# Low parts of the first tokens on VectorE, and another order and queue for the third pair's loads

**Profile.** The page is one execution under the profiler, slowest core; times in us unless marked ns, Lnnn a source line. Parts: engine busy times, 40 slices in busy tenths (PEclk is TensorE's granted clock), DMA queues, the critical chain, the costliest instruction groups (busy, mean ns, idle before and its releaser), DMA issues.

```text
span 813.7 us, 10651 instructions
## 1 busy us (share of the span) xinstructions
PE 797.3 (98%) x4015; PEld 687.0 (84%) x4015; DVE 375.0 (46%) x620; ACT 392.8 (48%) x636; POOL 245.8 (30%) x252
## 2 busy tenths in 40 slices
PE   7899999999989999999999999999999999999997
PEld 6899999999978888888888888888888888888886
DVE  6788888888774212131212221225433543344333
ACT  4789988988985423131112132334434333343332
POOL 4567767766885543000000034332100000000000
PEclk9999999999999999999999999999999999999999
DMA  7895586475301422000000022320000100010001
GB/s 150 181 192 114 129 173 138 86 152 120 102 1 40 149 86 89 1 1 0 1 1 1 0 78 81 101 77 27 1 0 1 53 1 0 1 52 0 1 1 52
DMA packets 62002, 49.51 MB, mean 61 GB/s; under 512 B 28592, under 2 KB 51840, under 8 KB 61824
## 3 DMA queue, kind: packets, MB, share of 16 engines
q1 hardware_dynamic: 61792, 48.83, 24.7%
q10 hardware_dynamic: 160, 0.00, 0.0%
HBM read 27.27 MB, written 3.15 MB: 37 GB/s over the span
## 4 chain that ended last, share of the span: by engine, by line
PE 88%; DVE 4%; ACT 3%; issue 2%; POOL 1%; DMA 1%; SPq 0%; ACTq 0%; POOLq 0%
PE ps L572 17%; PE ps L573 17%; PE ps L574 17%; PE ps L548 6%; PE ps L696 5%; PE ps L697 5%; PE ps L698 5%; PE ps L565 3%; PE ps L566 3%; PE ps L536 3%; PE ps L539 3%; DVE probs L955 1%; PE ps L499 1%; ACT body L736 1%; DVE body L966 1%
## 5 line engine op out<-in xcount | busy, mean ns | idle before, releaser
L572 PE MATMUL ps<-xh,arena 128*128 128x512 f32 x480 | 186.8, 389 | 0.0
L574 PE MATMUL ps<-xh,arena 128*128 128x512 f32 x480 | 186.8, 389 | 0.0
L573 PE MATMUL ps<-xl,arena 128*128 128x512 f32 x480 | 186.8, 389 | 0.0
L419 POOL TENSOR_TENSOR arena<-stage,arena 128x1024 fp32r<-128x1024 f32 (+1 forms) x26 | 73.4, 2832 | 253.2 <-ACT arena L766 253.0
L1016 DVE TENSOR_TENSOR gate<-ps,gate 128x512 f32<-128x512 f32 x36 | 24.9, 692 | 200.6 <-ACT gate L824 200.6
L966 DVE TENSOR_TENSOR body<-ps,body 128x768 fp32r<-128x768 f32 x96 | 91.6, 956 | 34.6 <-ACT body L736 33.5
L824 ACT ACTIVATE gate<-ps 128x512 f32<-128x512 f32 x36 | 21.5, 598 | 175.7 <-PE ps L574 175.7
L574 PEld LDWEIGHTS ps<-xh,arena 128*128 128x128 f32 x480 | 90.1, 188 | 18.7
L573 PEld LDWEIGHTS ps<-xl,arena 128*128 128x128 f32 x480 | 90.1, 188 | 18.6
L572 PEld LDWEIGHTS ps<-xh,arena 128*128 128x128 f32 x480 | 90.1, 188 | 18.7
L412 POOL TENSOR_SCALAR probs<-probs,small 128x768 f32<-128x768 f32 x96 | 86.3, 908 | 27.1 <-DVE small L960 24.4
(11 more groups left out here) (95 smaller groups left out, 1193.1 us busy)
## 6 DMA issues: line engine op xcount, KB each, us to landing
stage<-in_moe_w_out_dram SPq DMA_DIRECT2D x28, 256.0 KB, 3.4
body<-qh SPq DMA_DIRECT2D x15, 384.0 KB, 5.3
body<-kh SPq DMA_DIRECT2D x28, 192.0 KB, 5.2
stage<-in_moe_w_in_dram SPq DMA_DIRECT2D x16, 256.0 KB, 2.9
qn<-in_q_dram SPq DMA_DIRECT2D x16, 192.0 KB, 4.6
kn<-in_k_dram SPq DMA_DIRECT2D x16, 192.0 KB, 5.9
body<-ql SPq DMA_DIRECT2D x16, 192.0 KB, 5.6
vn<-in_v_dram SPq DMA_DIRECT2D x16, 192.0 KB, 2.5
```

What stands on the lines that cost most here:

```text
L572: pe.matmul(dst, wh, ah, start=start, stop=False)
L573: pe.matmul(dst, wh, al, start=False, stop=False)
L574: return pe.matmul(dst, wl, ah, start=False, stop=stop)
```

**Old kernel.**

| what | before |
|---|---|
| median of 3 runs | 814.59 us (814.48 to 816.78) |
| profiled execution: its own time | 815.85 us |
| span of the profiled execution | 813.7 us, mean granted clock 0.998 |
| PE busy | 797.3 us (98%) |
| DVE, ACT, POOL busy | 375.0, 392.8, 245.8 us |
| DMA moved | 49.51 MB, mean 61 GB/s |
| one DVE TENSOR_TENSOR of 128x512 (line 1016) | 692 ns |
| idle time of ACT ahead of step 6's high part, waiting for PE, at 26.2 us | 0.41 us |

**Task.**

```python
q_bits = (np.einsum('bhsd,dk->bhsk', q, proj) > 0)       # k_bits alike; bucket = bits as a number
mask = q_bucket[:, :, :, None] == k_bucket[:, :, None, :]
scores = np.where(mask, scale * np.matmul(q, k.transpose(0, 1, 3, 2)), -1e9)
attn = np.exp(scores - max); attn = attn / (attn.sum(-1) + 1e-9)
x = (attn @ v)                                            # to 1536 tokens x 512
x = (sigmoid(x @ w_gate) * (x @ w_val)) @ w_out           # 512 -> 1536 -> 512
h = x @ w_in                                              # 512 -> 2048
out = np.where(h >= 1, h, np.where(h <= -1, 0, (h + 1) ** 2 / 4)) @ w_out2
```

**Change tried.** Four operations (`low_x0`, each making a 128x512 part of xl) move from GpSimd's list, steps 5 to 8 of the last pair, to VectorE's, steps 4 to 7. The third pair's queries are no longer loaded by SyncE during the placing of the second pair, but by two DMAs that ScalarE issues after the exponential of step 5. The third pair's keys are loaded by SyncE after the four code DMAs of the second pair's first head, and before the four of its second head; they stood ahead of all eight.

```diff
             for i in range(1, NP):
                 place_q(i, (0, 1))
-                if i + 1 < NP:
+                if 1 < i < NP - 1:
                     load_q(i + 1)
                 place_k(i, (0, 1))
-                if i + 1 < NP:
+                if i == 1:
+                    place_codes(i, (0,))
                     load_k(i + 1)
-                place_codes(i, (0, 1))
+                    place_codes(i, (1,))
+                else:
+                    if i + 1 < NP:
+                        load_k(i + 1)
+                    place_codes(i, (0, 1))
                 load_v(2 * i)
...
@@ gpsimd
-            def low_x0(c):
-                pool.wait_ge(xh_ready, c // 2 + 1)
-                last = pool.tensor_tensor(xl[:, c:c + 1, :], group_x(0, c, 1), xh[:, c:c + 1, :].bitcast(F32),
-                                          ALU.subtract)
-                if c % 2:
-                    last.then_inc(xl_ready, 1)
...
-                if i == NP - 1 and 5 <= u < 5 + KT:
-                    low_x0(u - 5)
...
@@ scalar
                 exponential(g)
+                if g == 5:
+                    act.wait_ge(q_turned, 2)
+                    for xx in range(2):
+                        act.dma_start(qn[:, :, xx, :], qv[4 + xx]).then_inc(q_in, 16)
...
@@ vector
+            def low_x0(c):
+                dve.wait_ge(xh_ready, c // 2 + 1)
+                last = dve.tensor_tensor(xl[:, c:c + 1, :], group_x(0, c, 1), xh[:, c:c + 1, :].bitcast(F32),
+                                         ALU.subtract)
+                if c % 2:
+                    last.then_inc(xl_ready, 1)
...
                 if g >= LAG:
                     low_probs(g - LAG)
+                if i == NP - 1 and 4 <= u < 4 + KT:
+                    low_x0(u - 4)
```

**Effect.** Change in run time: -0.5%.

The changed kernel took 811.75 us (median of 8 runs, 810.89 to 812.65); the kernel before took 815.23 us in the same comparison (814.18 to 816.81). The ratio is 0.995, with a 95% interval of 0.9937 to 0.9962: 3.5 us faster. The profiled execution took 811.8 us, with a span of 809.8 us (before: 815.85 and 813.7).

What follows compares the result with a forecast made beforehand. TensorE, busy for 98% of the span, was taken to bound nearly all of the kernel. The terms 3.6 - 1.2 + 1.0 gave about 3.4 us less, 811.2 us, with 809.6 to 814.7 us expected.

Steps and rivals of the forecast that it cites:

- The second pair waits for the codes of its first head: Start of second pair: codes start about 2.9 us earlier, so the 1.92 us wait and low clock vanish, 3.6 us.
- Taking the queries off SyncE helps: Before the second pair: the third pair's queries, 1.59 us of SyncE's issuing, no longer stand ahead of the first head's codes.
- An issue costs ScalarE its own time: ScalarE issuing the queries takes about 1.6 us in its order, with 0.4 us slack: up to 1.2 us back.
- The low clock costs 1.7 us: Behind the second pair's first pause: four microseconds at clock 0.62 and 0.53 cost 1.7 us, and should vanish.
- The low parts on VectorE give about 1 us net: End of attention: GpSimd's sums start about 1.6 us sooner, VectorE's extra work gives back half to one microsecond.
- The strongest way to the other side: Second pair's wait and low clock stay, ScalarE's issues cost 1.6 us, VectorE's work 2.8 us: about 817 us; slower 0.10.

Runs made afterwards that it cites:

- a third kernel: Changed kernel with the third pair's queries back on SyncE and the low parts earlier, in VectorE's gaps in steps 2 and 3: 810.89 us (0.9943).
- the first pause filled: Kernel before, plus 12 transposes of the identity ahead of the second pair's first scores: 815.3 us against 814.53 (1.0005).

**Why the prediction of 811.2 us was right.**

The main cause: TensorE had two pauses in its attention steps, 1.92 us ahead of the second pair of heads and 2.42 us ahead of the last scores. The change cuts the first to 0.61 us and removes the second, and with them goes the low clock that such pauses bring in many runs. Measured were 811.75 us against 815.23 us, 3.5 us less, where 811.2 us and 3.4 us less than 814.59 were forecast.

The sum holds, but its parts do not, so its closeness is partly luck. The forecast gave 2.4 us to the first pause (3.6 for it and its low clock, less 1.2 for ScalarE's issues) and 1.0 us to the second. By the medians of the parts run alone, it is the other way round. With both loads moved and the low parts left on GpSimd the kernel took 813.8 us against 815.4, 1.6 us less; with the low parts alone moved to VectorE it took 812.8 us, 2.6 us less. The two add up to 4.1 us, not 3.5; their intervals (0.3 to 2.8 us and 1.8 to 4.6 us) are wide enough for that.

- **The second pair waits for the codes of its first head, behind the DMAs ahead of them, and moving the keys behind these codes ends that wait: right.** The codes are four small DMAs. In all seven profiles with a pause there, the last of them landed 0.09 us before TensorE's start, and the last copy for that head 1.7 to 3.9 us before it. With only the keys moved, the pause of 1.92 us was gone altogether. That the codes would be issued 2.9 us earlier was right too (2.76 us). What failed is that the wait should vanish in the changed kernel: 0.61 us stayed, because the codes took 8.4 us from first issue to last landing, against 7.0 us before and 4.4 us with only the keys moved.
- **Taking the queries off SyncE helps: wrong.** The forecast counted SyncE's 1.6 us of issue time as time won. With the queries alone moved to ScalarE's queue the kernel took 817.0 us against 815.4, no gain and perhaps a loss, with a pause of 2.29 us. What counted was the load on the DMA engines, which are busy all the time there. The keys' copies took 7.4 us from issue to landing in the changed kernel and 5.4 before. Between 26 and 31 us the engines moved 186 GB/s with the second queue beside them, and 225 without it, at nearly the same busy share. With an eighth of the query bytes (one run), or with the same loads two steps later, the pause was gone. From the second to the fourth pair's queries the two profiles with this load on ScalarE and the keys behind the codes took 51.62 and 51.84 us. The four profiles that differ there only in having it on SyncE took 50.71, 50.74, 50.98 and 51.28 us, the last with a pause of 0.29 us. So the queries' move in that place cost 0.3 to 1.1 us, 0.8 us by the means.

DMA listing of the kernel before, 22 to 36 us (KB each, median us to landing):

```profile
body<-kh SPq DMA_DIRECT2D x4, 192.0 KB, 5.4
qn<-in_q_dram SPq DMA_DIRECT2D x2, 192.0 KB, 6.3
```

and of the changed kernel, from 22 to 36 us:

```profile
body<-kh SPq DMA_DIRECT2D x4, 192.0 KB, 7.4
qn<-in_q_dram ACTq DMA_DIRECT2D x2, 192.0 KB, 8.5
```

By the Trainium skill, "DMA: Bandwidth & Descriptors", section "Issuing engines are not separate DMA queues", DMAs started by different engines run on the same DMA engines and interleave, and only issue time is saved. The landing times above agree; that the total rate falls as well is what these traces add: with the queries on ScalarE's queue at this step four kernels moved 186, 195, 210 and 214 GB/s from 26 to 31 us, and seven with them on SyncE ahead of the copies 220 to 227.

Windows of the kernel before and of the changed kernel (the last two columns are the DMA engines' busy share and GB/s):

```profile
26.00:31.00 5.00, 4.58 (x32) 4.05 (x31) 4.95 (x9) 3.93 (x9) 4.25 (x7) 1.00 1.11 225
```

```profile
26.00:31.00 5.00, 4.52 (x32) 3.99 (x30) 4.88 (x9) 3.83 (x9) 4.22 (x7) 1.00 1.15 186
```

- **An issue costs ScalarE its own time, up to 1.2 us: too high, and in the wrong place.** The price of a ScalarE issue was sized from SyncE's 1.6 us. In the changed kernel the second issue lasted 1.28 us, ran beside an exponential, and ScalarE idled 0.2 us ahead of its next operation, which began 0.05 us behind the issue's end. In one other profile it lasted 2.41 us, ScalarE idled 1.32 us and TensorE 0.79 us; with the later pairs' queries issued by ScalarE too, each pair took about 0.1 us more. So the 1.2 us that I set aside stood in, by luck, for what the later codes cost.
- **The low clock costs 1.7 us, and goes with the first pause: the size too high, the place mostly wrong.** With a pause of 2.00 us and no low clock the same stretch was 1.28 us shorter than with a pause of 1.92 us and the low clock; why it costs less than the 1.7 us worked out from the granted clock was not shown. Nor does a pause bring it every time: a pause of 1.92 us and one of 2.29 us ahead of the second pair did, one of 2.00 us did not; of the pauses of about 2.45 us at the end of attention, the profiled kernel before shows 1.00 after it, the one with only the keys moved 0.65, the one with both loads but not the low parts moved 0.67. The forecast tied the clock to the first pause, because the one profile showed it there. Over the runs the mean clock goes mostly with the second one: with the first pause kept and the second removed (low parts alone), 8 of 10 runs had a mean granted clock of 1.0; with the first removed, cut or filled and the second kept, 1 of 30. The kernel before, with both, had 1.0 in 15 of 57 runs (median 814.3 us), 0.998 or 0.999 in 24 (815.05 us) and 0.996 or less in 18 (816.5 us); the changed kernel had 1.0 in all 8. One stretch of low clock as in the profile, 1.7 us of 814, makes a mean of 0.998. As an estimate, of the 3.5 us the pauses make about 2.5 (814.3 to 811.75) and the clock the remaining 1 us.
- **The low parts on VectorE give about 1 us net: right in sign, too small.** Moved alone they gave 1.66 us in the trace, and 2.6 us in the measured time; the rest is about what the low clock costs, which was gone from 8 of the 10 runs. In the trace of the changed kernel the last pause of 2.42 us is gone, with 0.2 us from the step beside it, less about 1.05 us by which four steps of the last pair before it became longer. The forecast took the gain as the 1.6 us by which GpSimd's sums come sooner, when it was TensorE's whole pause, and charged 0.5 to 1 us for VectorE. Placing them in VectorE's gaps or leaving two on GpSimd cost about the same (1.15 and 1.07 us), so a better place was not found. What sets this floor was not shown.
- **A loss that was not foreseen:** from the first hidden tile to the end the changed kernel takes 0.4 us longer (550.2 against 549.8). The kernels with the low parts moved show 549.8 to 550.2, those without 549.8 to 550.0; it may be scatter, and its cause stays open.

The strongest way to the other side was that the step waits for the copied keys or for something behind them, so that nothing is gained there. The traces rule out the copies: the first head's last copy landed at 34.93 us before and 34.33 us in the changed kernel, 2.7 and 2.0 us before its last code. The 0.61 us that stayed are a wait for the codes too.

Better than the changed kernel in the trace are two versions: with the queries' load left on SyncE 810.6 us was measured (ratio to before 0.9942, interval 0.9929 to 0.9954), with the queries on ScalarE two steps later 810.4 us (0.9953, 0.9936 to 0.9969). Both have no pause ahead of the second pair in their profiles (a third kernel, with the same program as the first up to the last pair, had one of 0.29 us); their times alone do not tell them from the changed kernel (0.9937 to 0.9962).

**What to carry to other kernels.**

Where the DMA engines are busy all the time, count what they still have to move ahead of the small transfer that the next stage waits for, not the time its issuer spends: put the bulk load behind it, and don't send it through another queue at the same time, where it mixes with what must land first. Price a pause of TensorE twice, once for itself and once for the clock that it may bring, and look at the clocks of many runs before the second is booked, and before it is booked with one pause and not another: here the one profile had it behind the first pause, while over the runs it went mostly with the second. And where several engines work in one ring at nearly full pace, an in-order engine that is late for one small operation (a sum over three columns) can cost more than the four large ones that are moved away from it.

**What the runs showed of the hardware.**

- Two queues at once were slower than one: from 26 to 31 us 186 to 214 GB/s in four kernels against 220 to 227 in seven with one queue, at nearly the same busy share, with 192 KB loads of 256-byte rows mixed in between the copies.
- The issue of such a load on ScalarE took 0.55 to 0.61 us for the first and 0.9 to 1.3 us for the second, once 2.41 us. ScalarE's running exponential went on beside it; the operation behind came 0.20 us late after 1.28 us and 1.32 us late after 2.41 us.
- One 128x512 subtraction took 0.68 to 0.9 us on VectorE and 1.26 to 1.29 us on GpSimd, and two took 2.47 us on VectorE beside a GpSimd subtraction, which itself slowed from 1.01 to 1.34 us. The Trainium skill, "GPSIMD Engine Reference", section "Specifications", says that GpSimd's SBUF interfaces are shared with VectorE and are contended for by VectorE's instructions with two SBUF inputs, of which this subtraction is one; the trace agrees.
- Removing a low-clock stretch in one place did not remove it from the run: with the first pause filled, the profile shows it behind the second, and all 10 runs had a mean clock below 1.0. With the second pause removed and the first left, 8 of 10 had 1.0.
